# Sums of the W2 blocks: high parts in buffers of their own, another release of the raw W2 place, single places for U and V

### Which function is being tuned?

```python
def _moe2_ref(x, w_gate, w1, w2):            # x 3072x512, w1 8x512x1024, w2 8x1024x512
    ...                                      # P: gates, 3072x8
    for e in range(E):
        h = np.maximum(x @ w1[e], 0.0)
        ye = h @ w2[e]
        out += P[:, e:e + 1] * ye
    return out
```

### Which lines change?

The high parts of the W2 block sums no longer overwrite the raw W2 place: they go to a buffer of their own, T_HIGH, in `tmp[:, 0:2]`. The place is refilled after `t_sum` and `w2_lo` instead of after `t_lo` and the store of the high parts. T_HIGH takes the space of the two places of V, so U and V of this pair have one place each. ScalarE converts the sums earlier in its order, ahead of `copy_v`. SyncE issues the stores of the sums of a unit after the next W1 load. The first reuse of these places in the second pair waits for the last of them.

```diff
         T_SUMS = tmp[:, 2:4, :].rearrange("p a (b n) -> p (a b) n", b=2)
+        T_HIGH = tmp[:, 0:2, :].rearrange("p a (b n) -> p (a b) n", b=2)
+        U_1, V_1 = tmp[:, 4, :], tmp[:, 5, :]
         U_AT = (tmp[:, 4, :], tmp[:, 5, :])
-        V_AT = (tmp[:, 0, :], tmp[:, 1, :])
...
                     if item_w2(w) == item - 2 and w >= M1:
-                        sp.wait_ge(t_lo, w - M1 + 1)
-                        sp.wait_ge(s_th, 16 * (w - M1 + 1))
+                        sp.wait_ge(t_sum, 4 * (w - M1 + 1))
...
             def keep_t_hi(u):
                 sp.wait_ge(t_hi, u + 1)
-                sp.dma_start(w2n_kept[u, :, 0, 4:8], b_blocks(M1 + u)).then_inc(s_th, 16)
+                sp.dma_start(w2n_kept[u, :, 0, 4:8], T_HIGH).then_inc(s_th, 16)
...
             for u in range(1, V2):
                 load_up(C1 + u)
+                if u > 1:
+                    keep_t_hi(u - 2)
+                    keep_t_lo(u - 2)
                 keep_down(M1 + u - 1)
-                keep_t_hi(u - 1)
                 load_down(M1 + u)
-                keep_t_lo(u - 1)
                 keep_up(C1 + u)
+            keep_t_hi(V2 - 2)
+            keep_t_lo(V2 - 2)
             keep_down(M1 + V2 - 1)
             keep_t_hi(V2 - 1)
             fetch_up(C1 + V2)
...
             def block_sums_lo(u):
                 pool.wait_ge(t_hi, u + 1)
-                nc.gpsimd.tensor_tensor(T_SUMS.bitcast(F32R), T_SUMS, b_blocks(M1 + u), ALU.subtract).then_inc(t_lo, 1)
+                nc.gpsimd.tensor_tensor(T_SUMS.bitcast(F32R), T_SUMS, T_HIGH, ALU.subtract).then_inc(t_lo, 1)
...
             for u in range(V2):                      # ScalarE, first pair
-                u_at, v_at = U_AT[u % 2], V_AT[u % 2]
+                u_at, v_at = U_1, V_1
...
-                if u < 2:
+                if u == 0:
                     act.wait_ge(f_lo, 4 * M1)
                 else:
-                    act.wait_ge(e_lo, 4 * (u - 1))
+                    act.wait_ge(e_lo, 4 * u)
                 copy_u(c, u_at)
...
                 first_h_hi(u, 0, bank[BANK_A][:, :], 0, 0)
+                act.wait_ge(t_sum, 4 * u + 4)
+                if u > 0:
+                    act.wait_ge(s_th, 16 * u)
+                nc.scalar.activation(T_HIGH.bitcast(F32R), T_SUMS, ACT.Copy).then_inc(t_hi, 1)
                 if n is not None:
                     operand_hi(n, p + 1, 1, c)
                 copy_v(c, v_at)
...
                 first_h_hi(u, 2, bank[BANK_B][:, :], 0, 1)
-                act.wait_ge(t_sum, 4 * u + 4)
-                act.wait_ge(w2_lo, kept_w2(w) + 1)
-                nc.scalar.activation(b_blocks(w).bitcast(F32R), T_SUMS, ACT.Copy).then_inc(t_hi, 1)
...
                 elif pos == 2:                       # hidden_hi, second pair's first unit
                     act.wait_ge(w1_lo, 4 * (2 * V1 + V2))
-                    act.wait_ge(t_lo, V2)
-                    act.wait_ge(s_th, 16 * V2)
+                    act.wait_ge(w2_lo, V1 + V2)
...
                 if k < 2:
-                    act.wait_ge(e_lo, 4 * V2 + 4 * k - 4)
+                    act.wait_ge(e_lo, 4 * V2)
...
                 if k == 0:                           # ahead of the write of A11
-                    act.wait_ge(e_lo, 4 * V2)
+                    act.wait_ge(t_lo, V2)
+                    act.wait_ge(s_th, 16 * V2)
```

### What did one profiled run look like?

One profiled execution on the slowest core, in us unless ns is written; L12 is line 12 of the kernel. 1 busy time (PEld: TensorE's weight loads), 2 busy tenths in 40 slices (PEclk: granted clock), 3 DMA queues, 4 the chain that ended last, 5 costly groups with the idle time before them and its releaser, 6 DMA issues.

```text
span 2908.6 us, 44866 instructions
## 1 busy us (share of the span) xinstructions
PE 2694.1 (93%) x17568; PEld 2300.3 (79%) x17568; DVE 1480.3 (51%) x2807; ACT 1123.9 (39%) x1957; POOL 1582.1 (54%) x1304
## 2 busy tenths in 40 slices
PE   7879999999888887887887899999998999999999
PEld 6668788788667666676676799999998899999998
DVE  3464544544574344344344455555555555555555
ACT  4453422323323223223223344444444444444443
POOL 1056400201656556556555577677666866766766
PEclk9999999999999999999898999999999999999999
DMA  7656534433444454454444464454454555545543
GB/s 176 156 172 220 221 132 154 166 137 135 164 183 181 186 191 174 185 193 172 184 188 174 182 232 175 180 203 181 175 203 152 181 205 201 191 169 199 198 168 145
DMA packets 184497, 522.36 MB, mean 180 GB/s; under 512 B 55264, under 2 KB 119520, under 8 KB 165088
## 3 DMA queue, kind: packets, MB, share of 16 engines
q1 hardware_dynamic: 184288, 519.50, 49.0%
HBM read 359.02 MB, written 160.50 MB: 179 GB/s over the span
## 4 chain that ended last, share of the span: by engine, by line
PE 62%; POOL 19%; DMA 11%; DVE 3%; SPq 2%; issue 2%; ACT 1%; POOLq 0%; DVEq 0%; ACTq 0%
PE bank L885 32%; PE bank L988 21%; DMA raw<-in_moe_w_dram 10%; PE bank L962 6%; POOL W L642 5%; POOL tmp L674 3%; POOL W L651 3%; PE bank L808 2%; POOL Ws L631 1%; POOL tmp L669 1%; POOL Ws L636 1%; POOL tmp L667 1%; POOL X L679 1%; POOL tmp L665 1%; POOL tmp L664 1%
## 5 line engine op out<-in xcount | busy, mean ns | idle before, releaser
L885 PE MATMUL bank<-X,W 128*128 128x512 f32 x5550 | 1452.7, 401 | 150.0 <-ACT tmp L1231 116.2
L885 PEld LDWEIGHTS bank<-X,W 128*128 128x128 f32 x5550 | 1031.1, 193 | 375.9 <-ACT tmp L1231 125.4
L1573 DVE SCALAR_TENSOR_TENSOR Y<-bank,gate,Y 128x256 f32<-128x256 f32 x1504 | 623.4, 477 | 411.4 <-PE bank L988 410.0
L988 PEld LDWEIGHTS bank<-W2n,H 128*128 128x128 f32 x5376 | 705.5, 192 | 50.2 <-issue 11.5
L988 PE MATMUL bank<-W2n,H 128*128 128x256 f32 x5376 | 717.2, 283 | 11.9 <-DVE Y L1573 10.5
L759 POOL TENSOR_TENSOR H<-tmp,H 128x512 fp32r<-128x512 f32 x352 | 449.5, 1299 | 143.4 <-ACT H L1357 143.4
L962 PE MATMUL bank<-W,hid 128*128 128x512 f32 x1536 | 411.7, 409 | 0.0
L962 PEld LDWEIGHTS bank<-W,hid 128*128 128x128 f32 x1536 | 309.3, 202 | 69.5
L1357 ACT ACTIVATE H<-tmp 128x512 fp32r<-128x512 f32 x352 | 211.9, 628 | 218.9 <-POOL tmp L754 125.4
L679 POOL TENSOR_TENSOR X<-Y,X 128x1024 fp32r<-128x1024 f32 x30 | 78.0, 2606 | 388.2 <-ACT X L1185 388.2
L1546 DVE SCALAR_TENSOR_TENSOR Y<-bank,gate,Y 128x512 f32<-128x512 f32 x224 | 167.2, 747 | 184.6 <-PE bank L962 184.0
(11 more groups left out here) (113 smaller groups left out, 2298.0 us busy)
## 6 DMA issues: line engine op xcount, KB each, us to landing
W<-w_kept SPq DMA_DIRECT2D x88, 1792.0 KB, 11.0
W2n<-w2n_kept SPq DMA_DIRECT2D x64, 1536.0 KB, 7.4
w_kept<-W SPq DMA_DIRECT2D x44, 1792.0 KB, 8.7
raw<-in_moe_w_dram SPq DMA_DIRECT2D x64, 512.0 KB, 4.5
w2n_kept<-W SPq DMA_DIRECT2D x32, 1024.0 KB, 4.3
w2n_kept<-raw SPq DMA_DIRECT2D x32, 512.0 KB, 4.4
w2n_kept<-tmp SPq DMA_DIRECT2D x32, 512.0 KB, 5.0
W2n<-w2n_kept SPq DMA_DIRECT2D x64, 256.0 KB, 3.0
```

Of the source, the lines that this page charges most:

```text
L885: last = nc.tensor.matmul(into[:, :], W1[:, c % 2, ws, w_slot, kc, :], X[:, pos, xs, kc, :], start=(start and kc == 0 and n == 0), stop=(k ...
L988: last = nc.tensor.matmul(ps[:, m * D // 2:(m + 1) * D // 2], H[:, h, a, at:at + P], W2n[k % 2][:, b, blk, :], start=(q in (0, 5) and m == ...
L1573: nc.vector.scalar_tensor_tensor(out=y, in0=ps, scalar=by, in1=y, op0=ALU.mult, op1=ALU.add).then_inc(z_acc, 1)
```

### What were the times without the change?

| what | value |
| --- | --- |
| the profiled execution's own time | 2910.31 us |
| its span | 2908.6 us |
| PE, busy share of the span | 93% |
| DVE, busy share | 51% |
| ACT, busy share | 39% |
| POOL, busy share | 54% |
| HBM read and written | 359.02 MB and 160.50 MB |
| stretch 750 to 1613 us (expert units of the first pair): PE busy, POOL busy, granted clock | 724.06 us, 494.83 us, 0.91 |
| stretch 1613 to 2908 us (the other two pairs): PE busy, POOL busy, granted clock | 1275.29 us, 907.58 us, 0.99 |

### What happened to the run time?

Run time went down by 5.1%.

| | before | after |
| --- | --- | --- |
| median, us | 2906.68 | 2758.69 |
| lowest to highest, us | 2904.96 to 2909.94 | 2755.11 to 2761.51 |
| span of the profiled execution, us | 2908.6 | 2757.2 |
| mean granted clock of the profiled execution | 0.967 | 0.985 |
| W1 load to W1 load, mean of the first pair's rounds, us | 27.22 | 22.13 |

Each median is over 4 runs. The ratio is 0.9489, with a 95% interval of 0.9473 to 0.9505. The means of the last row are distances between the starts of the chain's W1 loads: 759.22 to 1548.69 us over 29 rounds before, 780.30 to 1399.89 us over 28 rounds after.

What follows compares the result with a forecast made beforehand. A loop through GpSimd and the DMA queue was taken to bound the first pair's rounds: 27.0 us falling to 21.9. About 31 rounds saving 5.1 us each give 158 us, less 2 at the join: 2906 - 156 = 2750 us, range 2722 to 2792.

Steps and rivals of the forecast that it cites:

- The loop as the limit: First pair's rounds: GpSimd and the DMA queue bound the round; TensorE's 20.4 us comes close but doesn't take over.
- The length of the new round: First pair of the expert stage: 13.1 + 8.4 = 21.5 us, plus 0.4 us, 21.9 us a round.
- 8.4 us for the load: W1 load behind kept W1: 2.36 MB take 5.5 us, plus about 2.9 us of start and landing.
- 0.4 us for what else might hold it: Added to the round for the sums' conversion ahead of `copy_v` and the low sums queued behind kept W1.
- The number of rounds: First pair: about 31 rounds save 5.1 us each, 158 us.
- The join: Join with the second pair: A11 now waits for t_lo and the high store; 2 us taken off the saving.
- The way to a slower kernel: Sums' stores behind the big store hold block sums, `copy_v` and TensorE: 28 us a round, about 2935 us; slower 0.03.
- the early release of the W2 place: W2 place released before `up_lo`: the next W1 load needs only `up_lo`'s end; 2.82 us of L674 run under it.
- the smaller queue ahead of the load: Transfers going out together with the W1 load: about 3.4 MB before, 8 us; then only 2.36 MB, 5.5 us.

### Why was the prediction right?

The main cause, shown by experiments: in the 32 units of the first pair a round was a serial loop, from GpSimd's low parts of W1 through SyncE's order to the next raw W1 load and back to GpSimd's sums, and TensorE waited for it. SyncE issued that load behind a wait for GpSimd's last piece, and behind the W2 load and the store of the low sums. The change takes those from between. A round went from 27.22 to 22.13 us, 5.09 us less, which over 30 rounds is 153 us; the two profiled spans differ by 151.4 us, the two medians by 148.0 (the profiled execution before was 3 us above its median).

**The loop as the limit.** The prediction said that GpSimd and the queue, not TensorE, set the round, and that they would still do so afterwards, only just. Both hold. GpSimd's wait for the W1 load fell from 331.0 us to 192.0 us in all and is still the longest. With the load and the small stores put ahead of the 1792 KB store of the kept W1 block the chain became TensorE alone, 20.40 us a round (20.86 on average, with the six rounds at the start), and the kernel took 2716.57 us.

**The length of the new round.** Predicted: 13.1 us of GpSimd's work, 8.4 us for the load, 0.4 us for what else might hold it, 21.9 us. Measured: 13.06 us, then 8.6 to 9.5 us from the low parts to the next sums, 22.13 us on average. The load was taken too short by 0.7 us (22.13 less 13.06 is 9.07 us, against 8.4), of which the 0.4 us set aside for other waits made up a part. As the round before was also a little longer than the one it was read from (27.22 against 27.0 us), the saving is 5.09 us a round, as predicted (5.1). That it is met so closely is luck: both rounds were put 0.2 us too short, and the two errors cancel.

**The number of rounds.** The prediction multiplied the saving by 31. The chain has 30 full rounds between the first unit and the join, which makes 5 us of the difference between 2750 and 2759. The first unit's last piece also starts 2.7 us later than before (758.1 against 755.4 us), but that isn't shown to come from the change: over all kernels tried it starts anywhere from 750.4 to 758.1 us, and at 750.4 and 754.8 us in two that are alike up to there.

**The join.** The prediction took 2 us off the saving at the join with the second pair, because ScalarE's first write of A11 there now waits for the last low part of the sums. That wait came, 2.3 us of ScalarE's time, but the join as a whole got shorter: from the last unit's low parts of W1 to the last piece of the sums it took 42.1 us before and 39.8 us after. Two things pull against each other there. The early conversion lets the first fetch of a kept W1 block leave at 1438.73 us, ahead of need; before, it left behind the conversion (1597.14) and was in the chain with 8.45 us, and with the conversion alone put back late the stretch took 43.0 us. The new place of the stores costs: the last block sums wait 7.9 us for the store of the low sums, and with the stores alone in their old place the stretch took 33.4 us. A further wait at the join is in both kernels: a fetch of a kept W1 block behind two fetches of W2 blocks, 4.7 us of TensorE's time in the changed kernel and 7.1 us once the rounds ran at TensorE's speed. Issued earlier in that faster version, it was worth 9.0 us.

**The way to a slower kernel.** It was said that the stores of the sums, behind the big store, could hold the next block sums and TensorE with them, with rounds of 28 us. That wait exists. In the changed kernel it is hidden behind the wait for the W1 load in nearly all rounds: it came up for 0.6 us in one round, and for 7.9 us in the last unit, which has no W1 load. With the W1 load ahead of the kept block and the sums still behind it, it took over, a round was 22.7 us, and the kernel took 2773.64 us, 15 us more than the change. A mean round of 28 us, as that case had it, was seen in no run.

**Which part of the change did it.** The prediction gave the gain to the early release of the W2 place and to the smaller queue ahead of the load together. With the stores of the sums left in their old order, the buffers, the release and ScalarE's order gave 68 us (2839.61 us). With the old buffers and releases and only the W1 load and the kept block put ahead of the W2 load in SyncE's order, the kernel took 2774.86 us, and with the best order 2721.23 us, less than the change with all its parts. So the new release of the W2 place wasn't needed for the gain: what had to go was that the W1 load, which needs another place, stood behind the W2 place's wait in SyncE's program order. The release is needed only for the order that the change chose, in which the old one would wait for a store that SyncE issues later. The single places of U and V cost nothing (2908.63 us with them alone, ratio 1.0001). The early conversion on ScalarE, which the prediction feared for 0.4 us a round together with the queued low sums, is, if anything, a small gain: put back late, the kernel took 2766.88 us, 8 us more. The traces put that on the join, above, and on rounds 0.36 us longer, in which VectorE's subtraction ran into GpSimd's low parts of W1 (5.33 us in a round in place of 4.89); no run moved that subtraction alone.

On the queue, the Trainium skill, page "DMA: Bandwidth & Descriptors", section "Queues, rings and completion order", says that on each DMA engine descriptors are taken in the order of the ring, while completion isn't guaranteed in that order. The runs agree with the first half: directly behind the 1792 KB store the W1 load landed 8.1 to 9.4 us after its issue, in one round in which it was issued ahead of the store and of the sums it took 4.1 us, and with the store behind the load and the sums the mean round went from 22.13 to 20.86 us with the same bytes. No run here bears on the second half.

### What carries over to other kernels?

When one engine issues all transfers in program order, read for each load what stands ahead of it: waits that belong to another buffer, and bytes that nobody needs soon. Put the loads that somebody waits for first, then the small stores whose buffers are reused next, then the large stores; here that was worth more than the buffers of their own (187 us for the order alone, 68 us for the buffers, the earlier release and ScalarE's order). Move the bulk behind all of them, not only behind the first: with the load ahead of the large store and the two small stores still behind it, the kernel was 15 us slower than with the load behind it too.

### What did the runs show of the hardware?

- TensorE's matmuls at full speed are 227 ns apart (1.36 us for six). Behind a gap of 5.37 us six took 2.92 us, which is the lower of its two levels, 1.2 in place of 2.4 GHz. The granted clock of the rounds went from 0.92 to 0.99 as the gaps shrank, and shrinking the gaps gave that back at no further work.
- GpSimd's subtraction of 128x1024 elements for the low sums took 2.84 us (median) in the kernel before and 2.40 us in the changed one. It also took 2.40 us in the kernel before with only SyncE's order changed, on the same operands, so it is what runs beside it, not where its operands lie, that matters. The traces name the neighbour: in all 24 of 32 units before in which it took 2.83 to 2.86 us, VectorE's `hid<-tmp,hid`, with two operands from tiles in SBUF, was running when it started, and in the eight others (2.38 to 2.50 us) it wasn't. The other way round, when VectorE's instruction started second, it took up to 2.75 us in place of 0.7 and ended about half a microsecond after GpSimd's. So of two such instructions the one that starts second is the one that takes longer. No run moved one of them alone.
- A raw load of 512 KB took 4.5 us from issue to landing (median over all 64 in the kernel before), and 8.1 to 9.4 us directly behind a store of 1792 KB in the changed kernel.
